# Three-layer kernel (short causal convolution, two dense blocks): the first tile is prepared in another order and by other engines

### Which function is being tuned?

```python
w = weight - np.max(weight, axis=-1, keepdims=True)
w = np.exp(w)
w = w / (np.sum(w, axis=-1, keepdims=True) + 1e-09)
x_pad = np.concatenate([np.zeros((B, pad, D)), x], axis=1)     # pad = 6
out = np.einsum('hk,bskhg->bshg', w, x_unf)                    # x_unf: windows of 7
...
h = np.maximum(x @ w_in, 0.0)
x = h * h @ w_out
...
h = x @ w_in2
g = np.where(h > 0.0, h, np.exp(np.minimum(h, 0.0)) - 1.0)
result = g @ w_out2
```

### What was edited?

Only the start is different: tile 0's x, its first two pairs of up products, and who makes the parts of the first weights.

- Tile 0's x comes in three transfers: channels 0 to 127 from SyncE, channels 128 to 191 in two from ScalarE's queue, each with two of the four batches on one half of the partitions. So `conv_b` of tile 0 is 256 columns wide, two batches below and two above.
- VectorE makes the seven half-width taps of `conv_b` first, then three of `conv_a`, the low part of `mov_b` in two pieces of 64 x 256, then the other four of `conv_a`. After them it makes the low part of the first upper weights (GpSimd's before), of `mov_a`, and of `mov_s`, the latter in two pieces that read one half of the partitions and write the other.
- ScalarE makes the high parts, `mov_s` too, in two such pieces; two DMAs on its queue copy each piece of `mov_b` to the other half of the partitions (`first_double_b`). No DMA exchanges `mov_a` for tile 0.
- Upper and lower weights have semaphores of their own, and a chunk's upper weights are loaded ahead of its lower ones.
- GpSimd waits for the low part of `mov_s` (`x0_s_lo_done`) before its first instruction, and takes the wide low part of the lower weights ahead of the narrow one.
- TensorE multiplies 24 times two products of 256 columns of weights by weights into banks 2 and 3, whose values are overwritten, and then runs `first_ups`: pairs 0 and 1 together, in the order in which the operands are made.
- SyncE's load of tile 1's x waits for the taps of tile 0 alone.

```diff
+    HALF_COLS = (slice(0, N // 2), slice(N // 2, N))
+    WARM = 24
...
-            sp.dma_start(x_cols[:, :, HALO:HALO + P], x_view[:, :, 0:P]).then_inc(x_loaded, 16)
-            load_chunk(0, w_in1, w_out1, w1_loaded[0])
-            load_chunk(1, w_in1, w_out1, w1_loaded[1])
-            swap_mov(0, 0)
-            load_next_x(1, 1)
-            load_chunk(2, w_in1, w_out1, w1_loaded[2])
-            load_chunk(3, w_in1, w_out1, w1_loaded[3])
+            sp.dma_start(x_cols[:, 0:BATCH, HALO:HALO + P], x_view[:, 0:BATCH, 0:P]).then_inc(x0_a_loaded, 16)
+            for c in (0, 1):
+                load_up(c, w_in1, w1_up_loaded[c])
+                load_down(c, w_out1, w1_down_loaded[c])
+            sp.wait_ge(tap0_b_done, TAPS)
+            sp.wait_ge(tap0_a_done, TAPS)
+            load_x(1)
+            for c in (2, 3):
+                load_up(c, w_in1, w1_up_loaded[c])
+                load_down(c, w_out1, w1_down_loaded[c])
...
+            pool.wait_ge(x0_s_lo_done, 2)
             for c in range(CHUNKS):
-                pool.wait_ge(w1_hi_done, 2 * (c + 1))
-                lo_parts(0, c, w1_up_done[c], w1_down_done[c], 0)
+                if c > 0:
+                    pool.wait_ge(w1_up_hi_done, c + 1)
+                    up_lo_part(0, c, w1_up_done[c])
+                pool.wait_ge(w1_down_hi_done, c + 1)
+                down_lo_parts(0, c, w1_down_done[c])
...
+                pe.wait_ge(w1_up_hi_done, 1)
+
+                for n in range(WARM):
+                    for t, rows in enumerate(ROWS):
+                        pe.matmul(bank_h[2 + t][:, 0:2 * P], up_hi[0][rows, 0, 0:P], up_hi[0][rows, 1, 0:2 * P],
+                                  start=True, stop=True)
+                pe.wait_ge(x0_b_lo_done, 2)
+                pe.wait_ge(x0_b_doubled, 32)
+                for q in range(2):
+                    product(q, up_hi, mov_b, 2, 0, start=True)
+                    product(q, up_hi, mov_b, 2, 1)
+                pe.wait_ge(x0_a_hi_done, 1)
+                for q in range(2):
+                    product(q, up_hi, mov_a, 0, 0)
+                pe.wait_ge(w1_up_done[0], 1)
+                for q in range(2):
+                    product(q, up_lo, mov_b, 2, 0)
+                    product(q, up_lo, mov_a, 0, 0)
+                pe.wait_ge(x0_s_hi_done, 2)
+                pe.wait_ge(x0_a_lo_done, 1)
+                for q in range(2):
+                    product(q, up_hi, mov_a, 0, 1)
+                    product(q, up_hi, mov_s, 1, 0)
+                    product(q, up_lo, mov_s, 1, 0)
+                pe.wait_ge(x0_s_lo_done, 2)
+                for q in range(2):
+                    product(q, up_hi, mov_s, 1, 1, stop=True).then_inc(h_ready, 1)
...
+            def first_x():
+                for rows, at in zip(ROWS, (0, 2)):
+                    act.dma_start(x_cols[rows, BATCH:BATCH + 2, HALO:HALO + P],
+                                  x_view[rows, BATCH + at:BATCH + at + 2, 0:P]).then_inc(x0_b_loaded, 16)
...
+            def first_double_b():
+                act.wait_ge(x0_b_lo_done, 2)
+                for rows, other, half_cols in zip(ROWS, (HIGH, LOW), HALF_COLS):
+                    act.dma_start(mov_b[0][other, :, half_cols].bitcast(F32), mov_b[0][rows, :, half_cols].bitcast(F32))\
+                       .then_inc(x0_b_doubled, 16)
...
+            for k in range(TAPS):
+                first_tap(1, k, tap0_b_done)
+            dve.wait_ge(x0_a_loaded, 16)
+            for k in range(3):
+                first_tap(0, k, tap0_a_done)
...
+            for k in range(3, TAPS):
+                first_tap(0, k, tap0_a_done)
+            dve.wait_ge(w1_up_hi_done, 1)
+            dve.tensor_tensor(up_lo[0][:, :, chunk_cols(0)], raw_up[:, :, chunk_cols(0)],
+                              up_hi[0][:, :, chunk_cols(0)].bitcast(F32), ALU.subtract).then_inc(w1_up_done[0], 1)
```

More of the change, by code:

```diff
@@ L276, in up, with first_ups, product @@
                 done.then_inc(h_ready, 1)
+            def first_ups():
+                def product(q, weights, mov, i, part, start=False, stop=False):
+                    for t, rows in enumerate(ROWS):
+                        done = pe.matmul(bank_h[2 * q + t][:, :], weights[0][rows, i, q * P:(q + 1) * P],
+                                         mov[0][rows, part, :], start=start, stop=stop)
+                    return done
+                pe.wait_ge(w1_up_hi_done, 1)
+                for n in range(WARM):
+                    for t, rows in enumerate(ROWS):
+                        pe.matmul(bank_h[2 + t][:, 0:2 * P], up_hi[0][rows, 0, 0:P], up_hi[0][rows, 1, 0:2 * P],
[21 more added lines that the diff above has]
+                    product(q, up_hi, mov_s, 1, 1, stop=True).then_inc(h_ready, 1)
             def down_project(b, kind, h, q):
@@ L285, in down_project @@
                 if kind == FIRST and h == 0 and q % CP == 0:
-                    pe.wait_ge(w1_down_done[q // CP], 2)
+                    pe.wait_ge(w1_down_done[q // CP], 1 if first else 2)
                 def hi_products(t, columns, banks):
@@ L301, in down_project @@
                     pe.wait_ge(halves_b_done, half)
+                if first and kind == FIRST and h == 0:
+                    pe.wait_ge(w1_down_done[0], 2)
                 if first:
@@ L317, in steps @@
                         if q + 1 < PAIRS:
-                            up(b, kind, h, q + 1)
+                            if not (kind == FIRST and h == 0 and q == 0):
+                                up(b, kind, h, q + 1)
                         elif h == 0:
@@ L416, in steps @@
                             hi_x(b + 1, 1, q - 1)
+            first_x()
             act.wait_ge(taps_step, 2)
             act.activation(taps_exp[:, :, :], tap_w[:, :, :], ACT.Exp).then_inc(taps_exp_done, 1)
[L420 to L423 removed]
+            hi_up(0)
+            first_hi_b()
+            hi_down(0)
+            first_double_b()
+            hi_up(1)
+            first_hi_a()
+            hi_down(1)
             steps(0, FIRST)
```

118 lines of the change are left out of this document (83 added, 35 removed).

### What did one profiled run look like?

The page is one execution under the profiler, slowest core; times in us unless marked ns, Lnnn a source line. Parts: engine busy times, 40 slices in busy tenths (PEclk is TensorE's granted clock), DMA queues, the critical chain, the costliest instruction groups (busy, mean ns, idle before and its releaser), DMA issues.

```text
span 2256.5 us, 50993 instructions
## 1 busy us (share of the span) xinstructions
PE 2218.7 (98%) x19456; PEld 1824.8 (81%) x19456; DVE 1751.2 (78%) x2903; ACT 1546.8 (69%) x2826; POOL 45.9 (2%) x36
## 2 busy tenths in 40 slices
PE   5999999999999999999999999999999999999998
PEld 3788888888888888888888888888888888888887
DVE  7787777787777877777877778777778777787777
ACT  4666677766677666777666776667776677676675
POOL 5300000000000000000000000000000000000000
PEclk9999999999999999999999999999999999999999
DMA  4210111101111101111011111011110111110101
GB/s 113 72 32 26 33 40 31 40 24 30 35 35 35 30 26 33 40 31 40 18 35 35 31 40 30 26 33 40 31 38 18 33 40 31 40 30 24 35 21 29
DMA packets 80821, 79.22 MB, mean 35 GB/s; under 512 B 5024, under 2 KB 70560, under 8 KB 80800
## 3 DMA queue, kind: packets, MB, share of 16 engines
q1 hardware_dynamic: 80800, 78.93, 13.6%
HBM read 24.39 MB, written 12.58 MB: 16 GB/s over the span
## 4 chain that ended last, share of the span: by engine, by line
PE 97%; DVE 1%; ACT 1%; DMA 0%; issue 0%; SPq 0%; DVEq 0%; ACTq 0%
PE bank_h L274 46%; PE bank_a L291 20%; PE bank_a L311 10%; PE bank_b L311 10%; PE bank_b L291 10%; DVE conv_b L460 0%; DVE act_lo L502 0%; DVE conv_a L460 0%; DMA x_cols<-in_x_dram 0%; ACT act_hi L377 0%; DMA mov_s<-mov_a 0%; ACT relu L372 0%; ACT act L382 0%; DVE conv_b L457 0%; DVE mov_a L465 0%
## 5 line engine op out<-in xcount | busy, mean ns | idle before, releaser
L502 DVE TENSOR_TENSOR act_lo<-act,act_hi 128x512 fp32r<-128x512 f32 x1024 | 687.4, 695 | 305.6 <-ACT act L382 285.5
L291 PE MATMUL bank_a<-act_hi,down 64*128 64x512 f32 x4096 | 621.7, 387 | 1.1 <-DVE sum_a L483 0.7
L393 ACT CAST act_hi<-act 128x512 fp32r<-128x512 f32 x512 | 318.6, 622 | 339.2 <-DVE act L510 338.0
L291 PEld LDWEIGHTS bank_a<-act_hi,down 64*128 64x128 f32 x4096 | 384.1, 185 | 82.4 <-ACT act_hi L393 1.2
L372 ACT ACTIVATE relu<-bank_h 128x512 f32<-128x512 f32 x512 | 278.6, 597 | 227.5 <-PE bank_h L274 227.5
L311 PE MATMUL bank_a<-act_lo,down 64*128 64x512 f32 x2048 | 404.3, 391 | 6.6 <-DVE act_lo L502 6.4
L311 PE MATMUL bank_b<-act_lo,down 64*128 64x512 f32 x2048 | 399.7, 387 | 0.0
L291 PE MATMUL bank_b<-act_hi,down 64*128 64x512 f32 x2048 | 389.3, 387 | 0.0
L510 DVE TENSOR_TENSOR act<-bank_h,expo 128x512 f32<-128x512 f32 x512 | 354.1, 692 | 17.5
L388 ACT ACTIVATE expo<-bank_h 128x512 f32<-128x512 f32 x512 | 278.0, 595 | 106.0 <-PE bank_h L274 103.3
L274 PE MATMUL bank_h<-mov_a,up_hi 64*128 64x512 f32 x2048 | 317.3, 388 | 24.0 <-DMA mov_s<-mov_a 24.0
(11 more groups left out here) (45 smaller groups left out, 1690.4 us busy)
## 6 DMA issues: line engine op xcount, KB each, us to landing
mov_s<-mov_a SPq DMA_DIRECT2D x128, 256.0 KB, 3.4
x_cols<-in_x_dram SPq DMA_DIRECT2D x32, 536.0 KB, 4.3
mov_b<-mov_b SPq DMA_DIRECT2D x32, 256.0 KB, 4.2
out_dram<-sum_a SPq DMA_DIRECT2D x32, 256.0 KB, 2.7
out_dram<-out_b SPq DMA_DIRECT2D x32, 128.0 KB, 2.4
raw_down<-in_moe_w_out_dram SPq DMA_DIRECT2D x16, 192.0 KB, 3.2
raw_up<-in_moe_w_in_dram SPq DMA_DIRECT2D x16, 128.0 KB, 3.4
raw_up<-in_moe_w_in_dram SPq DMA_DIRECT2D x16, 64.0 KB, 3.2
```

The lines of the kernel that those rows point to most:

```text
L291: pe.matmul(bank[:, :], down[kind[h]][rows, f, cols], act_hi[s][rows, :], start=first and t == 0 and n == 0, stop=False)
L393: act.copy(act_hi[s][:, :], act32[s][:, :]).then_inc(hi_ready, 1)
L502: dve.tensor_tensor(act_lo[s][:, :], act32[s][:, :], act_hi[s][:, :].bitcast(F32), ALU.subtract)\
```

### What were the times without the change?

| what | value |
|---|---|
| median of three runs | 2257.91 us (2257.11 to 2259.38) |
| profiled execution, device time | 2258.32 us |
| profiled execution, span | 2256.5 us |
| mean granted TensorE clock | 0.999 |
| TensorE busy | 98% of the span |
| VectorE busy | 78% |
| ScalarE busy | 69% |
| GpSimd busy | 2% |

### Did it help?

Change in run time: -0.26%.

The changed kernel takes **2252.50 us** (median of 9 runs, 2250.30 to 2252.88); the kernel before, on the same chip, 2258.14 (9 runs, 2257.11 to 2259.43). That is 5.6 us less, a ratio of 0.9974 with a 95% interval of 0.9965 to 0.9983. The forecast was 2250.2 with a range of 2246.0 to 2254.5: right in direction and inside the range, with 2.3 us of gain that did not arrive. The profiled execution took 2252.51 us, its span is 2250.7, against 2256.5 before.

A forecast was written before the change was run, and what follows sets the result against it. TensorE, busy 98%, bounds the kernel, with VectorE setting the pace in tile 0's first half; only the start can change the end. -9.8 + 2.1 = -7.7 us gives 2250.2 (57%), range 2246.0 to 2254.5.

The forecast's parts named there:

- The start: Timetable from first loads to pair 0's products: taps from 4.6, doubling landed 14.6, pair 0 ready at 18.5 instead of 28.3.
- The harsher rule: At ScalarE's table load: a 1.38 us drain behind it would start taps near 5.9 and make the sum -6.4 us.
- What VectorE gives back: Tile 1's two taps and pair 0's low parts run beside GpSimd, so low parts end 7.7 us earlier, not 9.8.
- After that: Behind pair 0's low parts, everything up to VectorE's sum_a and beyond follows as before, 7 to 8 us earlier.
- The first rival: Early extra products do not hold TensorE's clock; first 36 products at half pace, gain -4.9, total 2253.0; 15%.
- VectorE loses nothing: Rival: VectorE's taps and low parts miss GpSimd's instructions, so the whole -9.8 us arrives, total 2248.1; 13%.
- The gain drains away: Rival: slow tile 1 taps through chunks 0 and 1 plus another half-clock fall leave some -3 us, 2254.9; 11%.
- Slower: Rival: half clock stays through tile 0's first half and TensorE becomes the bound, +17 us, 2275; 4%.
- GpSimd's wait costs nothing downstream: GpSimd, held until 17.1, still delivers chunk 0 by 19.5 (wanted about 20) and chunk 1's upper low part near 22 (wanted 24.5).
- the 9.8: Predicted head start in us: ScalarE gets its first work from pair 0 at 18.5 instead of 28.3, given full clock.

The follow-up runs named there:

- e3: The changed kernel with 16 and 10 more pairs of 256-column products in TensorE's two pauses before pair 0's low products; 2250.72 us, ratio 0.9972.
- e12: e10 plus e4's wait: GpSimd holds chunk 1's low parts of the lower weights until pair 0's low parts are made; 2245.33 us, ratio 0.9947.
- e8: The changed kernel with GpSimd's instructions cut to four columns each, TensorE taking other weights instead; 2238.06 us, ratio 0.9914.
- e1: The changed kernel without its 48 extra products on TensorE; 2251.41 us, ratio 0.9974.
- e2: The changed kernel without GpSimd's first wait, the one for the low part of mov_s; 2253.21 us, ratio 0.9982.
- e4: The changed kernel with GpSimd also holding chunk 1's low parts of the lower weights until pair 0's low parts are made; 2253.38 us, ratio 0.9983.
- e10: The changed kernel with the second block's weight casts on ScalarE and GpSimd's twelve low parts of that block held to given steps; 2244.18 us, ratio 0.9940.
- e9: The kernel before with one wait added: GpSimd waits for tile 0's two low parts of x; 2254.30 us, ratio 0.9987.

### Why was the prediction right, and where its size was off?

**The start** held nearly to the tenth. Taps from 4.85 (4.6 predicted), conv_b done at 8.3 (8.0), doubling landed at 14.26 (14.6), the 36 products in 4.4 us (4.1), relu at 18.45 (18.5), tile 1's first tap at 19.40 (19.4). Luck had a part in it: the 4.4 us need the full clock, which two other executions of the same start did not have (e3, e12). The extra products took 4.94 us (5.6). The harsher rule that was set against it, the drain behind a table load (ScalarE: Activation LUTs, section What ACT_TABLE_LOAD costs, in the Trainium skill), is not seen in the trace: the load ends at 3.48 and the exponential starts at 3.49.

**"What VectorE gives back"** is the step that failed in size. It took 2.4 us for the two taps and 2.7 for the low parts, from bounds of 1.3 to 3.2 and of 1.3 to 2.7, and gave back 2.1. Measured are 3.5 and 3.44, both above their bounds, and 3.9 were given back. The bounds came from rows that held GpSimd's work in part only (the pair of 2.74 at 35.48); in the change GpSimd works without a rest from 17.21 to 28.6 us, and each of VectorE's four instructions there waits. e8 shows that this is all of it: with GpSimd's work gone, the same four take 1.2 and 1.29. The total stayed inside the range, since this step was too cheap by 1.8 us and little more was lost behind it.

**"After that"**, everything was to follow by the same amount. It nearly did: 5.9 us at the low parts, 6.9 at sum_a (67.4 predicted, 68.17 measured), then 6.0, since the low parts behind sum_a fell beside GpSimd's last chunk for 0.84 us longer than before. From pair 0's first low part to sum_a VectorE's row is 44.1 us long before (30.96 to 75.04), 45.3 after, 42.5 in e1, 42.6 in e2, 43.7 in e3, 45.5 in e4. It stays within 3 us whatever was done to TensorE's clock or to the first meeting; what shortens it clearly is less work beside it: 37.5 in e10, 33.8 in e8 (21.34 to 55.15).

**The first rival** (the clock is not held at the start) did not come in the change's trace, but it did in those of e3 and e12, with the same start; so its chance was real. Its price of 2.8 us was wrong: e1 shows nothing measurable. In the change the half clock came elsewhere, near 28, 51 and 58 us. TensorE: Matmul & The Clock Gate, section Why this matters for your kernels (the Trainium skill), warns that idle stretches between bursts bring the low clock back, and the rows agree: near 28 us it is low after waits of 2.3 and 1.5 us. But TensorE then had VectorE to wait for anyway, and e3, which takes the first two falls away, is 0.5 to 1.8 us better, while e4, with none, is no better. **"VectorE loses nothing"** fell by the 3.44. **"The gain drains away"** was the nearest miss: its mechanism, slow taps and more half clock, is seen; it just took 3.9 us at one place and little later. **Slower** had no sign: TensorE never became the bound.

The prediction said that GpSimd's wait costs nothing downstream. TensorE indeed never waits for GpSimd's rows; but the wait is what puts GpSimd's first chunks beside VectorE's taps and low parts, where the 3.9 us are lost (in e2, without it, the two low parts take 1.29). On balance it is a part of the gain: 3.0 us alone (e9), and in the change 0.7 to 1.8 (e2), with intervals that overlap. The prediction counted its effect at the relu inside the 9.8 without a line of its own.

What stays open: why the row's remainder in e10 is still 3.7 us longer than in e8. GpSimd still has there its chunks of the first block and the low parts of two chunks of the second, and no run took either away by itself.

### What carries over to other kernels?

When TensorE gets a head start, look at what the engine between it and the next wait shares with others: here the gain at TensorE's first result counted 9.8, and 5.9 behind the first place where VectorE meets GpSimd. Price that meeting as up to a whole GpSimd instruction of waiting per VectorE instruction for as long as GpSimd has no rest, not by a mean over stretches. Holding GpSimd back moves the meeting and pays only where it moves into idle time of VectorE; giving some of its work to an engine with slack, and spreading the rest at one or two instructions per step, was worth more than the whole change (6.7 us in the kernel before, against 5.6). And compare more than one trace before calling a clock held: two traces of seven with the same start had it otherwise.

### What did the runs show of the hardware?

The meeting lengthens both sides. Three of GpSimd's instructions in the timeline of the change: the first with VectorE idle, the second begun 0.27 us ahead of VectorE's tap at 19.40, the third begun while VectorE was at work:

```profile
18.45 0.73 POOL L266 TENSOR_TENSOR down<-raw_down,down 128x256 fp32r<-128x256 f32 x1
19.13 1.83 POOL L259 TENSOR_TENSOR up_lo<-raw_up,up_hi 128x768 fp32r<-128x768 f32 x1
...
25.71 1.72 POOL L264 TENSOR_TENSOR down<-raw_down,down 128x512 fp32r<-128x512 f32 x1
```

The 128x256 one takes 0.73 at 18.45 and 1.17 at 22.35; the 128x768 one 1.83 at 19.13 and 2.27 at 23.48; the 128x512 one 1.29 at 17.21 and 1.72 at 25.71: each 0.43 or 0.44 longer. Others in the same timeline grow by less or more: the 128x512 one takes 1.47 at 20.91, the 128x768 one 2.38 at 35.41. The one at 19.13, which began first, is no longer than in the kernel before with VectorE idle (1.80 at 21.14); the tap that came second took 1.84, against 0.48 in e8. VectorE's low parts of 0.70 become 1.2 to 2.3. The Trainium skill says of this (SBUF — State Buffer, section SBUF: two separate sides) that the port pair which the two engines share is locked for a whole instruction, and whoever comes second waits. The rows fit that: the second low part begins at 23.99, beside GpSimd's instruction of 23.48 to 25.75, and ends 0.5 us after it. That it is the port was not tested by itself.

Half clock at TensorE's start need not show in the column of the granted clock: in e1 the window from 14 to 18 us reads 1.00, while the first eight real products take 2.08 us where the change takes 1.20. In e3, behind its extra products, the same window reads 0.58 and the eight take 2.07. The pace has to be read from the products.
